# Attention sums as two products of 64 rows and 65 columns, the banks of the turnings reordered, and one halving of the squares moved to VectorE

## What was changed

The sums become two products for each tile, one for each batch, of 64 rows and 65 columns. They write two banks, one of them the bank of the first turning until now, and the values are stored without zeros (65 columns instead of 130). The first turning therefore goes to the bank of the outputs, and the second to a bank of the sums once ScalarE has copied them; VectorE divides the first outputs earlier in its order. GpSimd stops the halving at 16 partial sums instead of 8, and VectorE adds up 16. Waits follow. The hunks left out only change the counts of semaphores for the squares in the same way.

```diff
--- before.py
+++ after.py
@@ -29,7 +29,6 @@
 PG = 3
 GT = RJ // PG
 HW = HD + 1
-VW = 2 * HW
 O_GROUPS = [(0, 5), (5, 9)]
 OG = len(O_GROUPS)
 WCH = 1024
@@ -91,8 +90,8 @@
     feat = [at(f"feat{a}", [P, 2 * RJ, FEAT], 9216 * a) for a in range(2)]
     qkT = [at(f"qkT{a}", [P, T2, P], 18432 + 4608 * a) for a in range(2)]
     qfT = at("qfT", [P, RJ, P], 27648)
-    kvz = at("kvz", [P, VW], 32256)
-    sq8 = [at(f"sq8{a}", [P, 2 * RJ, 8], 32800 + 576 * a) for a in range(2)]
+    kvz = at("kvz", [P, 2, HW], 32256)
+    sq16 = [at(f"sq16{a}", [P, 2 * RJ, HD // 4], 58496 + 1152 * a) for a in range(2)]
     om_r = at("om_r", [P, FEAT], 33952)
     om2 = at("om2", [P, FEAT], 34464)
     ssq = [at(f"ssq{a}", [P, 2 * RJ], 34976 + 96 * a) for a in range(2)]
@@ -100,15 +99,16 @@
     rec = at("rec", [P, RJ, 1], 35232)
     qk = [at("qk0", [P, 2 * RJ, HD], 36352), at("qk1", [P, 2 * RJ, HD], 63168)]
     stage = [at(f"stage{a}", [P, WCH], 40960 + 4096 * a) for a in range(2)]
-    ve = [at(f"ve{a}", [P, RJ, VW], 53760 + 4704 * a) for a in range(2)]
+    ve = [at(f"ve{a}", [P, RJ, HW], 53760 + 2368 * a) for a in range(2)]
     sqt = at("sqt", [P, 2 * RJ, HD], 49152)
     xs = at("xs", [P, RJ, 2, HD], 67776)
 
-    pj, tr, kv, nms = banks
+    pj, trkv, nms = banks
+    tr, kv = (trkv[:, r, :] for r in range(2))
     nm = [nms[:, r, :] for r in range(2)]
     last_x = (kv, tr, pj[1][:, 1, :])
 
-    qf_banks = (tr, nm[0], kv)
+    qf_banks = (nm[0], tr, kv)
     x_banks = (tr, nm[1], kv)
 
     ld_t = [sem(f"ld_t{a}") for a in range(2)]
...
@@ -246,16 +246,15 @@
         def squares(i, n, a):
 
             need(eng, ld_qk[a], 16 * (n + a))
-            need(eng, g_sq, 4 * i - 4)
+            need(eng, g_sq, 3 * i - 3)
             eng.tensor_tensor(sqt[:, :, :], qk[a][:, :, :], qk[a][:, :, :], ALU.mult).then_inc(g_sq, 1)
             w = HD // 2
-            for s in range(2):
-                eng.wait_ge(g_sq, 4 * i - 3 + s)
-                eng.tensor_tensor(sqt[:, :, 0:w], sqt[:, :, 0:w], sqt[:, :, w:2 * w], ALU.add).then_inc(g_sq, 1)
-                w //= 2
-            eng.wait_ge(g_sq, 4 * i - 1)
+            eng.wait_ge(g_sq, 3 * i - 2)
+            eng.tensor_tensor(sqt[:, :, 0:w], sqt[:, :, 0:w], sqt[:, :, w:2 * w], ALU.add).then_inc(g_sq, 1)
+            w //= 2
+            eng.wait_ge(g_sq, 3 * i - 1)
             need(eng, v_sq, i - 1)
-            eng.tensor_tensor(sq8[a][:, :, :], sqt[:, :, 0:w], sqt[:, :, w:2 * w], ALU.add).then_inc(g_sq, 1)
+            eng.tensor_tensor(sq16[a][:, :, :], sqt[:, :, 0:w], sqt[:, :, w:2 * w], ALU.add).then_inc(g_sq, 1)
 
         def squares_first(g):
 
...
@@ -348,8 +346,10 @@
             else:
                 need(eng, a_qf, 3 * i)
             for j in range(RJ):
-                mm = eng.matmul(kv[:, 0:VW], feat[a][:, j, :], ve[a][:, j, :],
-                                start=(j == 0), stop=(j == RJ - 1))
+                for r in range(2):
+                    rows = slice(HD * r, HD * r + HD)
+                    mm = eng.matmul(trkv[:, r, 0:HW], feat[a][rows, j, :], ve[a][rows, j, :],
+                                    start=(j == 0), stop=(j == RJ - 1))
             mm.then_inc(p_kv, 1)
 
         def turn_qf(i, n, a, g):
@@ -361,10 +361,8 @@
 
 
             if g == 0:
-                need(eng, a_qf, 3 * i)
+                need(eng, v_nm, OG * (i - 1) + 1)
             elif g == 1:
-                need(eng, v_nm, OG * (i - 1) + 1)
-            else:
                 eng.wait_ge(a_kv, i + 1)
             bank = qf_banks[g]
             for j in range(3):
@@ -377,7 +375,7 @@
 
             if g == 0:
                 eng.wait_ge(v_nm, 2 * OG * (n + 1))
-                eng.wait_ge(a_qf, 3 * unit + 1)
+                eng.wait_ge(a_qf, 3 * unit + 2)
             elif g == 2:
                 eng.wait_ge(a_qf, 3 * unit + 3)
             for j in range(3):
@@ -412,7 +410,7 @@
             for j in range(lo, hi):
                 for b in range(2):
                     mm = eng.matmul(nm[t][HD * b:HD * b + HD, (j - lo) * HW:(j - lo + 1) * HW],
-                                    qfT[:, j, HD * b:HD * b + HD], kvz[:, b * HW:(b + 1) * HW],
+                                    qfT[:, j, HD * b:HD * b + HD], kvz[:, b, :],
                                     start=True, stop=True)
             mm.then_inc(p_nm, 1)
 
@@ -486,7 +484,7 @@
 
             eng.wait_ge(p_kv, i + 1)
             need(eng, p_nm, OG * i)
-            eng.activation(kvz[:, :], kv[:, 0:VW], ACT.Copy, scale=1.0 / FEAT).then_inc(a_kv, 1)
+            eng.activation(kvz[:, :, :], trkv[:, :, 0:HW], ACT.Copy, scale=1.0 / FEAT).then_inc(a_kv, 1)
 
         def exps_a(i, n, a, g):
 
...
@@ -590,8 +588,8 @@
         neg = -0.5 * float(HD) ** -0.5
 
         def norms(i, n, a):
-            eng.wait_ge(g_sq, 4 * i)
-            eng.tensor_reduce(ssq[a][:, :], sq8[a][:, :, :], AX.X, ALU.add).then_inc(v_sq, 1)
+            eng.wait_ge(g_sq, 3 * i)
+            eng.tensor_reduce(ssq[a][:, :], sq16[a][:, :, :], AX.X, ALU.add).then_inc(v_sq, 1)
 
         def group(i, a, g):
 
...
@@ -701,10 +699,10 @@
                 invert(*w, 0)
             shift(*x, 0)
             if w:
+                divide(*w, 0)
                 denom(*w, 1)
             less(*x, 0)
             if w:
-                divide(*w, 0)
                 invert(*w, 1)
             top(*x, 1)
             if w:
@@ -2010,7 +2008,8 @@
         base = nc.sbuf_base - ARENA
         y_done = ctx.enter_context(nc.semaphore("y_done"))
         pj = [ctx.enter_context(nc.psum_tensor(f"pj{a}", [P, 2, 512], F32)) for a in range(2)]
-        tr, kv = (ctx.enter_context(nc.psum_tensor(name, [P, 512], F32)) for name in ("tr", "kv"))
+        trkv = ctx.enter_context(nc.psum_tensor("trkv", [P, 2, 512], F32))
+        tr, kv = (trkv[:, r, :] for r in range(2))
         nms = ctx.enter_context(nc.psum_tensor("nm", [P, 2, 512], F32))
         nm0, nm1 = (nms[:, r, :] for r in range(2))
         b0, b1, b2, b3 = (pj[a][:, r, :] for a in range(2) for r in range(2))
...
@@ -2084,14 +2083,11 @@
 
     qk = np.concatenate([units(k), units(q)], axis=2)
     qk_t = qk.reshape(UNITS, P, PG, 2, GT, HD).transpose(0, 3, 5, 2, 4, 1)
-    v_z = np.zeros((UNITS, P, RJ, VW), np.float32)
+    v_z = np.ones((UNITS, P, RJ, HW), np.float32)
+    v_z[:, :, :, 0:HD] = units(v)
     om_2 = np.concatenate([omega.T, omega.T])
-    for h in range(2):
-        rows = slice(HD * h, HD * h + HD)
-        v_z[:, rows, :, HW * h:HW * h + HD] = units(v)[:, rows]
-        v_z[:, rows, :, HW * h + HD] = 1.0
     return {"qk_t": qk_t.reshape(UNITS, P, T2 * P), "qk_n": qk.reshape(UNITS, P, 2 * RJ * HD),
-            "v_z": v_z.reshape(UNITS, P, RJ * VW), "om_2": om_2}
+            "v_z": v_z.reshape(UNITS, P, RJ * HW), "om_2": om_2}
 
 
 def kernel(**inputs):
```

More of the change, by code:

```diff
@@ L169, in straight @@
             else:
-                eng.wait_ge(g_sq, 4 * i - 11)
+                eng.wait_ge(g_sq, 3 * i - 8)
             eng.dma_start(qk[a][:, :, :].rearrange("p j d -> p (j d)"),
@@ L266, in squares_first @@
             w = HD // 2
[L267 to L272, removed]
+            eng.wait_ge(g_s1, 3 * g + 1)
+            eng.tensor_tensor(sqt[:, t, 0:w], sqt[:, t, 0:w], sqt[:, t, w:2 * w], ALU.add).then_inc(g_s1, 1)
+            w //= 2
+            eng.wait_ge(g_s1, 3 * g + 2)
+            eng.tensor_tensor(sq16[1][:, t, :], sqt[:, t, 0:w], sqt[:, t, w:2 * w], ALU.add).then_inc(g_s1, 1)
         def low(i, n, a, chunk):
@@ L297, in gpsimd @@
             squares_first(g)
-        eng.wait_ge(g_s1, 4 * PG)
-        eng.sem_inc(g_sq, 4)
+        eng.wait_ge(g_s1, 3 * PG)
+        eng.sem_inc(g_sq, 3)
         def pair(n):
@@ L579, in scalar @@
                     step(2 * n + a, n, a, False, chunk)
-        eng.wait_ge(g_sq, 4 * (UNITS - 2))
+        eng.wait_ge(g_sq, 3 * (UNITS - 2))
         eng.wait_ge(g_wl, NWIN + NWO)
@@ L617, in top_h @@
                 t = slice(2 * GT * g, 2 * GT * (g + 1))
-                eng.wait_ge(g_s1, 4 * g + 4)
-                eng.tensor_reduce(sq, sq8[1][:, t, :], AX.X, ALU.add).then_inc(v_n1, 1)
+                eng.wait_ge(g_s1, 3 * g + 3)
+                eng.tensor_reduce(sq, sq16[1][:, t, :], AX.X, ALU.add).then_inc(v_n1, 1)
                 eng.wait_ge(v_n1, g + 1)
@@ L2035, in build @@
         attn = attention(nc, ctx, qk_t, qk_n, v_z, om_2, moe_w_in, moe_w_out, xT, win, wo, ident,
-                         at_attention, (pj, tr, kv, nms), dense)
+                         at_attention, (pj, trkv, nms), dense)
         experts = experts_part(nc, ctx, logits, y_rows, y_early, y_done, moe2_w1, moe2_w2, out, ident, at,
```

## What the kernel has to compute

```python
def _attn_ref(q, k, v, omega):
    m, D = omega.shape
    scale = 1.0 / np.sqrt(np.sqrt(D))
    q_s, k_s = (q * scale, k * scale)
    def phi(x):
        proj = np.einsum('bhsd,md->bhsm', x, omega)
        sq = np.sum(x * x, axis=-1, keepdims=True) / 2.0
        h = proj - sq
        h = h - np.max(h, axis=-1, keepdims=True)
        return np.exp(h) / np.sqrt(m)
    q_p, k_p = (phi(q_s), phi(k_s))
    kv = np.einsum('bhsm,bhsd->bhmd', k_p, v)
    z = np.sum(k_p, axis=2)
    num = np.einsum('bhsm,bhmd->bhsd', q_p, kv)
    den = np.einsum('bhsm,bhm->bhs', q_p, z)[..., None] + 1e-06
    return (num / den).astype(np.float32)
...
# q, k, v: (4, 8, 576, 64), omega: (128, 64), all float32. Then a dense layer pair
# (2304 tokens, 512 -> 2048 -> 512, gated) and a choice of one of 8 experts per token
# (512 -> 1024 -> 512). The change touches the attention alone.
```

## Where the time went without the edit

| what | value |
|---|---|
| time, median of 3 runs | 768.9 us (768.38 to 769.44) |
| span of the profiled execution | 767.5 us |
| TensorE products busy | 753.8 us (98%) |
| TensorE weight loads busy | 675.1 us (88%) |
| VectorE busy | 343.2 us (45%) |
| ScalarE busy | 316.7 us (41%) |
| GpSimd busy | 346.1 us (45%) |
| products of the sums, L351 | 36.4 us busy, 288 records |
| between 20 and 120 us: TensorE, VectorE, ScalarE, GpSimd busy | 97.63, 80.25, 88.55, 90.49 us |
| DMA share between 20 and 120 us | 0.67 to 0.83 |

### One profiled run, no edit

The page is one execution under the profiler, slowest core; times in us unless marked ns, Lnnn a source line. Parts: engine busy times, 40 slices in busy tenths (PEclk is TensorE's granted clock), DMA queues, the critical chain, the costliest instruction groups (busy, mean ns, idle before and its releaser), DMA issues.

```text
span 767.5 us, 15037 instructions
## 1 busy us (share of the span) xinstructions
PE 753.8 (98%) x5326; PEld 675.1 (88%) x5327; DVE 343.2 (45%) x885; ACT 316.7 (41%) x699; POOL 346.1 (45%) x288
## 2 busy tenths in 40 slices
PE   8999999999999999999999999999999999999996
PEld 7888888888888888888888888999999999999996
DVE  6788877211123444244334446773862332332231
ACT  4898889333242322322242222454324325325220
POOL 6888892354222222222233222268627627528421
PEclk9999999999999999999999999999999999999999
DMA  9788871110050000200020000450173613521111
GB/s 336 283 283 303 322 262 32 42 42 27 1 204 16 1 1 0 109 0 0 0 83 27 1 1 0 168 194 28 32 261 106 197 56 123 163 61 31 31 62 33
DMA packets 26602, 75.30 MB, mean 98 GB/s; under 512 B 3248, under 2 KB 4656, under 8 KB 26432
## 3 DMA queue, kind: packets, MB, share of 16 engines
q1 hardware_dynamic: 22864, 64.13, 23.4%
q0 software_dynamic: 3264, 10.03, 4.4%
q10 hardware_dynamic: 432, 0.59, 0.2%
HBM read 61.11 MB, written 13.63 MB: 97 GB/s over the span
## 4 chain that ended last, share of the span: by engine, by line
PE 90%; DVE 4%; ACT 4%; issue 1%; POOL 0%; POOLq 0%; ACTq 0%; DVEq 0%
PE pj L854 24%; PE nm L1066 13%; PE pj L1523 8%; PE kv L1066 6%; PE tr L1066 6%; PE kv L1567 6%; PE nm L1567 6%; PE nm L1523 5%; PE kv L351 4%; PE pj L334 4%; PE nm L414 1%; PE pj L1580 1%; ACT qfT L482 1%; PE tr L1519 1%; DVE raw L1000 1%
## 5 line engine op out<-in xcount | busy, mean ns | idle before, releaser
L1039 POOL TENSOR_TENSOR gl<-sg,gh 128x512 fp32r<-128x512 f32 (+1 forms) x80 | 94.8, 1186 | 285.3 <-ACT gh L876 285.3
L870 DVE TENSOR_TENSOR sg<-pj,sg 128x512 f32<-128x512 f32 (+1 forms) x80 | 51.0, 637 | 210.6 <-ACT sg L863 210.6
L863 ACT ACTIVATE sg<-pj 128x512 f32<-128x512 f32 (+1 forms) x80 | 44.4, 555 | 140.3 <-PE pj L854 140.2
L854 PE MATMUL pj<-xh,win_h 128*128 128x512 f32 x256 | 100.0, 391 | 0.0
L854 PE MATMUL pj<-xh,win_l 128*128 128x512 f32 x256 | 99.6, 389 | 0.0
L854 PE MATMUL pj<-xl,win_h 128*128 128x512 f32 x256 | 99.6, 389 | 0.0
L876 ACT ACTIVATE gh<-sg 128x512 fp32r<-128x512 f32 (+1 forms) x80 | 47.4, 592 | 100.0 <-PE tr L1066 61.0
L1523 PE MATMUL pj<-xTh,W 128*128 128x288 f32 x320 | 71.3, 300 | 0.2 <-DVE xTl L1782 0.2
L1000 DVE SCALAR_TENSOR_TENSOR raw<-pj,xT 128x512 f32<-128x512 f32 x96 | 62.5, 689 | 20.0 <-ACT pj L941 13.2
L1327 POOL TENSOR_TENSOR W<-wraw,W 128x1024 fp32r<-128x1024 f32 x28 | 66.3, 2397 | 8.2 <-ACT W L1323 8.2
L854 PEld LDWEIGHTS pj<-xh,win_l 128*128 128x128 f32 x256 | 48.1, 188 | 10.0
(11 more groups left out here) (309 smaller groups left out, 1792.3 us busy)
## 6 DMA issues: line engine op xcount, KB each, us to landing
wraw<-in_moe_w SPq DMA_DIRECT2D x7, 2048.0 KB, 10.6
ve<-in_v_z SPq DMA_DIRECT2D x16, 585.0 KB, 5.4
qk<-in_qk_n SPq DMA_DIRECT2D x14, 576.0 KB, 6.7
qkT<-in_qk_t SPq DMA_DIRECT2D x14, 576.0 KB, 6.3
y_rows<-ys SPq DMA_DIRECT2D x18, 256.0 KB, 2.4
stage<-in_moe_w_in SPq DMA_DIRECT2D x8, 512.0 KB, 4.9
y_early<-ys SPq DMA_DIRECT2D x16, 256.0 KB, 2.9
stage<-in_moe_w_out SPq DMA_DIRECT2D x4, 512.0 KB, 4.2
```

Of the source, the lines that this page charges most:

```text
L854: mm = eng.matmul(ph[f % 3][:, 0:tiles_of(n) * P], w[f // F1A][:, c, f % F1A, :], x[:, c, :], start=(c == 0 and w is win_h and x is bh), s ...
L863: eng.activation(sg[f % 2][:, at], ph[f % 3][:, at], ACT.Sigmoid, scale=1.702).then_inc(a_sg, 1)
L870: eng.tensor_tensor(sg[f % 2][:, at], ph[f % 3][:, at], sg[f % 2][:, at], ALU.mult).then_inc(v_g, 1)
L1039: eng.tensor_tensor(gl[f % 3][:, at], sg[f % 2][:, at], gh[f % 3][:, at].bitcast(F32), ALU.subtract).then_inc(g_gl, 1)
```

## On the chip

New time over old: 1.0049, so close to no change.

The changed kernel took 773.1 us (median of 4 runs, 771.45 to 773.71) against 769.17 us for the kernel before (768.38 to 769.93): a ratio of 1.0049, 95% interval 1.0036 to 1.0062. It is slower by 0.5%. Its profiled execution took 771.45 us, with a span of 769.6 us against 767.5.

A forecast was written before the change was run, and what follows sets the result against it. TensorE was taken to bound the attention, with ScalarE's chain setting every second step: 0.55 saved less 0.2 us, for 7 pairs, gives 2.5 us, plus 0.5 at the start, 3.0 off 768.9. Predicted 765.9 us, range 763.0 to 769.3.

The forecast's parts named there:

- The narrow products: Attention sums on TensorE: 36 records of 64 rows and 65 columns take 1.7 us, about 0.55 us less a step.
- The bounds of the prediction: Time of the 36 sum records: 1.27 us if like output products, 2.4 us if like projections.
- the upper bound: Attention sums: 2.4 us if the 36 records go as the projections of 64 rows and 128 columns do.
- The new waits: First turning needs the divided outputs, second the copied sums: an estimated 0.1 to 0.2 us of new wait a step.
- The longer reduction: VectorE's 295 ns reduction reads twice as much: 0.15 to 0.2 us more in steps where TensorE waits for ScalarE.
- GpSimd's relief: GpSimd loses its third halving, 490 ns a step net, which moves its limit down but not the end.
- The start: Kernel start: about 0.5 us saved, as half the value bytes no longer stand before the second unit's loads.
- The period of a pair of steps: Attention loop: a pair takes about 14.75 us, so the later step, with the turning of outputs, is estimated at 7.6 us.
- The way to the other side: Products gain nothing (2.4 us), division wait and longer reduction add 0.3 us in 16 steps: 773 us; slower 0.10.

The follow-up runs named there:

- the last unit mended: Changed kernel with TensorE doing the first dense group before the first turning in the last unit; 770.74 us, ratio 1.0025.
- Moving work into the gap: Changed kernel, first dense group before the last unit's first turning, and each step the next projection's first tile between first and second turning; 772.62 us.

## Looking back

### Why the prediction was wrong

The prediction was 765.9 us, faster, from 768.9. The kernel is slower: 771.4 us in most runs at full clock, 2.5 us over before, and 773.1 in the median of the four runs of the comparison. The main cause is a new wait: TensorE may turn the second group of query features only once ScalarE has copied the sums, because the sums now fill two banks and one of them is needed for the turning. With that order (and the earlier division) alone, put on the kernel before with its wide products, it took 774.4 us, 5.7 us more; with the same order but the copy awaited one turning later it took 769.9 us. The wait so costs 4.5 us. The narrow products and what came with them give back 3.0 of the 5.7 us.

Two terms of the prediction failed, and its sign hangs on both (a step is one unit's pass through the loop, and two make a pair, since the outputs are turned in every second one). It took 0.55 us a step as saved by the narrow products, and 0.16 us was. And it named the new waits, at 0.1 to 0.2 us a step, but did not take them off: the steps that TensorE bounds stand in the sum with the whole 0.55 us. The waits measured 0.31 and 0.24 us.

Point by point:

- **The narrow products, forecast at 1.7 us for a unit's sums, 0.55 us less: mis-sized.** Read by starts they save 0.16 us a step (0.09 in front of the sums, 0.07 in them), 2.12 instead of 2.28 us by the row. The bounds of the prediction, 1.27 and 2.4 us, came from output products with 64 columns of weights and from projections with 128 columns of weights and 128 columns read. The weights decide: with 33 instead of 65 columns read, the sums still took 2.10 us, and with weights of 64 columns for most tiles 1.67 us. The sums load 64x128 weights 36 times, as the projections do 24 times, so the upper bound was the near one. The middle between the two bounds was a guess that no row supported.
- **The new waits, forecast at 0.1 to 0.2 us a step and left out of the sum: real, and 0.31 us in one step and 0.24 in the other.** The second turning started 0.32 us behind the first, and now starts 0.68 us behind it; the copy comes between. The copy itself takes 0.28 us; to it come the time until ScalarE begins it and until TensorE goes on, and in half of the steps ScalarE's exponentials in front of it. The loss in the loop is this difference, 0.31 and 0.24 lost against 0.16 gained: a pair of steps takes 16.02 instead of 15.80 us, and the loop is 1.8 us longer.
- **The last unit was left out of the prediction.** There VectorE divides only after 2.6 us of other work, and the first turning now needs that division: TensorE is idle for 1.01 us. With the dense group in front of that turning the kernel took 770.7 us instead of 771.4; the same wait put on the kernel before, alone, made it 769.7 us from 768.7.
- **The longer reduction, forecast to cost 0.15 to 0.2 us in every second step: right in size, wrong in effect.** It grew by 147 ns. With the squares' part alone on the kernel before, the step that waits for ScalarE grew by 0.14 us, the next one shrank by 0.15, and the kernel took 768.85 us against 768.9. In the changed kernel the old squares gave back 0.3 us at most. That GpSimd's relief is worth nothing was right.
- **The start, forecast at 0.5 us from smaller loads: not seen.** The second unit's sums began at 20.14 us against 20.28 in the kernel before, but the same sums began anywhere from 20.01 to 20.44 us in the five profiles of the changed kernel.
- **The period of a pair of steps was put at 14.75 us and is 15.80**, so the second step is 8.63 us and not 7.6. No row read for it has 14.75; it is near the 14.68 us between the next unit's sums at 74.49 us and a row of sums at 59.81 that the edge of a window had cut. The sum did not use it.
- **The way to the other side came out near the time, in part by luck.** The prediction wrote that products without gain (2.4 us) and 0.3 us of waits on the division and the reduction in each of 16 steps would give 773 us (16 x 0.3 us on 768.9 are 773.7), and gave slower 10%. The size of the wait was near. But it is the copy of the sums that TensorE waits for in the steps, the division costs in the last unit alone, the reduction next to nothing, and the products gain a little; and the median of 773.1 us holds two executions with a stretch at half clock. The wait on the copy could have been read from rows: in the kernel before the turnings follow the sums and one another at once, and the copy ends 0.24 us after the second turning has begun.

The rest of the measured loss is TensorE's clock. In 4 of the 12 executions of the changed kernel the mean granted clock is 0.995 and the time 773.15 to 773.9 us. One of them was caught in a trace: right behind the 1.01 us of idle time in the last unit the clock is granted at 0.5 (1.2 GHz), and from the first turning there to the second it takes 1.5 us longer. With that idle time taken out and nothing else changed, none of 11 runs did so. Why it needs more than the idle time stays open. The kernel before with 0.88 us idle there (11 runs), with 0.97 us and the whole new order (5 runs), and with 0.97 us and the copy awaited one turning later (11 runs) shows a mean clock of 0.997 or more in every run, though a fall had been expected in the first. The falls were all met in kernels with the narrow sums: 6 of 17 executions with either form of the squares, and the one with 33 columns read. But the one with 64 columns of weights kept the full clock behind 1.47 us of idle time. With the last unit mended and the sums moved ahead of the second projection, the clock fell too, near 21 us in both profiled executions, behind 1.52 us of idle time and under the narrow sums; it took 6 us to come back, and such runs were 3.3 us longer. That is a coincidence in place, not a shown cause.

No version beat the kernel before. By the starts the narrow products alone are worth about 2.2 us in this kernel (an estimate, 14 steps of 0.16 us); whether a bank for the second product that is free without a wait would give them was not tried, nor were the spare columns of the projections' banks. The Trainium skill (TensorEngine Tiling (Array Packing), "Gotcha 1: PSUM Pressure") says that different row tiles write to different banks; no run here put both products into one bank, so it was not tried whether that rule could be spared.

### What to carry to other kernels

Before splitting a product by rows, compare it with a row that has the same weights, not the same columns read: 64x128 weights cost 58 to 59 ns a record here with 65 columns and with 33. A second bank for the split has to be paid for by whoever used it; read in the timeline whether that engine has any room at that spot (here none: 0.32 us from turning to turning, and the copy ended 0.56 us after the first turning began). Price the last pass of a loop by itself, since the other engines do other work there. A term that is named has to stand in the sum. Moving work into the gap helped only in the steps that TensorE bounds: in the steps that wait for ScalarE it cost 0.27 us each.

### What was not expected of the hardware

- The granted clock fell to half behind an idle stretch of only 1.01 us, and the stretch behind it took 1.5 us longer; one trace shows it, and 3 more of the 12 executions of that kernel have the same mean clock and time. 27 executions with the wide sums and 0.88 to 0.97 us of idle time at the same place have a mean clock of 0.997 or more.
- Halving the columns read from 65 to 33 changed 36 records from 2.12 to 2.10 us, while halving the columns of the weights brought the halved ones from 59 to about 43 ns, and their loads from 188 to 134 ns.
- TensorE's busy time holds a part of its waits. The kernel before and the one with the new order alone have the same 5326 product records, but the second is busy for 756.3 us instead of 753.8, and idle for 16.3 instead of 13.7: half of the 5.1 us of longer span counts as busy. The starts in the timeline show the whole.
